# Evacuating the output before the next relu and squares, and starting the half-array work two items later

**Profile.** How to read it: one execution, slowest core, us unless ns; L and a number is a source line. 1 busy time by engine, 2 the same in 40 slices (tenths; PEclk the granted TensorE clock), 3 DMA queues, 4 the chain that set the end, 5 groups by cost and what they waited for, 6 DMA issues and landing times.

```text
span 1098.7 us, 25652 instructions
## 1 busy us (share of the span) xinstructions
PE 1050.9 (96%) x9368; PEld 949.2 (86%) x9368; DVE 900.8 (82%) x1461; ACT 905.9 (82%) x1748; POOL 837.3 (76%) x1222
## 2 busy tenths in 40 slices
PE   8899999999999999999999999999999999999998
PEld 8667988888999998888988888988998998888786
DVE  4786888888888888888888888888888888887866
ACT  3376888888888888888888888888888888888877
POOL 1775887887887887887887887887887888887840
PEclk9898999999999999999999999999999999999999
DMA  9700000000000000000000000000000000000000
GB/s 346 308 14 17 5 24 28 6 23 27 8 21 27 9 20 28 8 21 27 9 20 27 9 20 28 9 20 27 9 20 27 9 20 27 9 11 18 1 11 19
DMA packets 14875, 36.14 MB, mean 33 GB/s; under 512 B 1936, under 2 KB 10912, under 8 KB 14368
## 3 DMA queue, kind: packets, MB, share of 16 engines
q1 hardware_dynamic: 14752, 34.50, 9.1%
HBM read 23.40 MB, written 6.39 MB: 27 GB/s over the span
## 4 chain that ended last, share of the span: by engine, by line
PE 48%; ACT 24%; DVE 15%; issue 8%; DMA 2%; SPq 1%; POOL 1%; ACTq 0%; DVEq 0%; POOLq 0%
PE ps_o L759 11%; PE ps_h L714 11%; ACT sb_g_hi L1016 9%; DVE ps_h L1237 9%; PE ps_h L690 7%; PE ps_job L734 7%; PE ps_y L734 7%; ACT sb_square L1008 6%; ACT sb_square L1046 4%; DVE sb_g_lo L1222 2%; DVE sb_y_lo L1265 2%; ACT sb_out_ring L1062 2%; DVE sb_y L1260 1%; DMA sb_w_stage<-in_moe_w_out 1%; ACT sb_y_hi L1055 1%
## 5 line engine op out<-in xcount | busy, mean ns | idle before, releaser
L1368 POOL TENSOR_TENSOR sb_g_lo<-sb_square,sb_g_hi 128x500 fp32r<-128x500 f32 x376 | 479.6, 1275 | 31.3
L1237 DVE SCALAR_TENSOR_TENSOR ps_h<-sb_square,ps_h 128x500 f32<-128x500 f32 (+1 forms) x400 | 272.0, 680 | 88.4 <-ACT sb_square L1008 83.5
L1016 ACT ACTIVATE sb_g_hi<-ps_h 128x500 fp32r<-128x500 f32 (+1 forms) x400 | 236.3, 591 | 103.8 <-DVE ps_h L1237 103.7
L759 PE MATMUL ps_o<-sb_g_hi,sb_w_out_hi 64*128 64x500 f32 x746 | 290.5, 389 | 30.7 <-ACT sb_out_ring L1062 30.7
L1222 DVE SCALAR_TENSOR_TENSOR sb_g_lo<-ps_h,sb_g_hi 128x500 fp32r<-128x500 f32 (+1 forms) x400 | 270.8, 677 | 35.6 <-ACT sb_g_hi L1016 14.9
L714 PE MATMUL ps_h<-sb_y_hi,sb_w_in_hi 64*128 64x500 f32 x752 | 293.1, 390 | 0.4 <-DVE sb_g_lo L1222 0.3
L714 PE MATMUL ps_h<-sb_y_hi,sb_w_in_lo 64*128 64x500 f32 x752 | 290.2, 386 | 0.0
L714 PE MATMUL ps_h<-sb_y_lo,sb_w_in_hi 64*128 64x500 f32 x752 | 289.9, 386 | 0.0
L759 PE MATMUL ps_o<-sb_g_hi,sb_w_out_lo 64*128 64x500 f32 x746 | 287.5, 385 | 0.0
L759 PE MATMUL ps_o<-sb_g_lo,sb_w_out_hi 64*128 64x500 f32 x746 | 287.3, 385 | 0.0
L1227 DVE TENSOR_SCALAR sb_below<-ps_h 128x500 f32<-128x500 f32 (+1 forms) x376 | 252.6, 672 | 38.7 <-PE ps_h L690 38.7
(11 more groups left out here) (163 smaller groups left out, 2647.1 us busy)
## 6 DMA issues: line engine op xcount, KB each, us to landing
sb_q_ring<-in_q SPq DMA_DIRECT2D x25, 250.0 KB, 2.9
sb_kv_ring<-in_v SPq DMA_DIRECT2D x12, 512.0 KB, 14.3
out<-sb_out_ring SPq DMA_DIRECT2D x24, 250.0 KB, 2.1
sb_kv_ring<-in_k SPq DMA_DIRECT2D x11, 512.0 KB, 10.6
sb_probs_swap<-sb_probs_t SPq DMA_DIRECT2D x48, 95.7 KB
sb_w_stage<-in_moe_w_out SPq DMA_DIRECT2D x2, 1024.0 KB, 12.2
sb_w_stage<-in_moe_w_in SPq DMA_DIRECT2D x1, 1024.0 KB, 17.0
sb_w_in<-in_moe_w_in SPq DMA_DIRECT2D x1, 768.0 KB, 14.7
```

Of the source, the lines that this page charges most:

```text
L759: mm = pe.matmul(o_ps[:, 0:columns], weights, moving, start=(f == 0 and half == 0 and part == 0), stop=(f == TILES - 1 and half == 1 and p ...
L1016: nc.scalar.activation(g1_hi[:, place % SPLIT_RING, 0:width(n)], h1_bank(n, place), ACT.Relu).then_inc(g1_hi_ready, 1)
L1237: nc.vector.scalar_tensor_tensor(h, square1[:, place % WORK_RING, 0:width(n)], 1.0, h, ALU.min, ALU.add).then_inc(g1_summed, 1)
L1368: nc.gpsimd.tensor_tensor(g2_lo[:, place % SPLIT_RING, 0:columns], square, as_f32(hi), ALU.subtract).then_inc(g2_split, 1)
```

**Old kernel.**

- median of the runs: 1102.67 us
- the profiled execution's own time: 1100.79 us
- its span: 1098.7 us
- TensorE busy: 1050.9 us (96%)
- VectorE busy: 900.8 us (82%)
- ScalarE busy: 905.9 us (82%)
- GpSimd busy: 837.3 us (76%)
- evacuation of the output, L1062: x25, median 768 ns

**Computes.**

```
a2k = sm(agents, k)                # softmax over 12480 tokens, 49 agents, C = 128
x   = sm(q, agents) @ (a2k @ v)    # 12480 x 128
h   = x @ w_in                     # MLP1: 128 -> 2048
g   = where(h >= 1, h, where(h <= -1, 0, (h + 1) ** 2 / 4))
x   = g @ w_out                    # 2048 -> 128
h   = x @ w_in2                    # MLP2: 128 -> 2048
r   = maximum(h, 0)
out = (s * r * r + b) @ w_out2     # 2048 -> 128
```

**Patch.** ScalarE's evacuation of `o_ps` stands in the same step, but behind `round_g1` and ahead of the relu and both squares. The half-array form of the steps begins at item 26 instead of item 24: items 24 and 25, in which MLP2 has its first two items, use the whole array. The counts that pair the halves start two items later to match. In the step with the scores of a later chunk, the last of those small products stands ahead of the first product of the output instead of behind it.

```diff
--- before.py
+++ after.py
@@ -54,6 +54,9 @@
 FIRST_BANKS = 5
 
 FIRST_ITEMS = 24
+
+
+HALVES_FROM = FIRST_ITEMS + 2
 
 
 EARLY = 6
@@ -343,7 +346,7 @@
 
         def in_halves(i, j):
 
-            return FIRST_ITEMS <= i * TILES + j < ITEMS
+            return HALVES_FROM <= i * TILES + j < ITEMS
 
         def after_mlp1(i):
             return isinstance(i, int) and i >= CHUNKS
@@ -679,11 +682,11 @@
                 if half == 0 and part == 0:
                     if j == 0:
                         pe.wait_ge(probs_t_ready, i + 1)
-                    if j == 1 or n == FIRST_ITEMS + 1:
+                    if j == 1 or n == HALVES_FROM + 1:
                         pe.wait_ge(probs_swapped[phase], 32 * (len(range(phase, i + 1, CHUNKS_PER_TRIP)) - (phase == 0)))
                     pe.wait_ge(g1_split, h1_before(n))
                 if half == 1 and part == 0:
-                    pe.wait_ge(h1_half_done, n - FIRST_ITEMS + 1)
+                    pe.wait_ge(h1_half_done, n - HALVES_FROM + 1)
                 columns, rows = width(n), agent_rows[half]
                 weights = (m_hi, m_lo)[part][rows, j * 128:(j + 1) * 128]
                 moving = probs_swap[rows, phase, 0:columns] if odd else probs_t[rows, phase, 0:columns]
@@ -707,7 +710,7 @@
                     if n < H2_BANKS:
                         pe.wait_ge(g1_split, last_first(h2_ps[n]) + 1)
                 if half == 1 and part == 0:
-                    pe.wait_ge(h2_half_done, n + 1)
+                    pe.wait_ge(h2_half_done, n - (HALVES_FROM - TILES - MLP2_DELAY) + 1)
                 columns, rows = width(n), halves[half]
                 weights = (w_in2_hi, w_in2_hi, w_in2_lo)[part][rows, f * 128:(f + 1) * 128]
                 moving = (y_hi, y_lo, y_hi)[part][rows, place // TILES, 0:columns]
@@ -727,7 +730,7 @@
                         pe.wait_ge(g1_used, n)
                     pe.wait_ge(g1_split, n + 1)
                 if half == 1 and part == 0:
-                    pe.wait_ge(y_half_done, n - FIRST_ITEMS + LAG1 + 1)
+                    pe.wait_ge(y_half_done, n - HALVES_FROM + LAG1 + 1)
                 columns, rows, slot = width(n), halves[half], place % SPLIT_RING
                 weights = (w_out1_hi, w_out1_lo, w_out1_hi)[part][rows, f * 128:(f + 1) * 128]
                 moving = (g1_hi, g1_hi, g1_lo)[part][rows, slot, 0:columns]
@@ -838,8 +841,8 @@
                     score_half(i, phase, 1, 1)
                     h2_half(*at, 0, 2)
                     score_half(i, phase, 1, 2)
+                    score_half(i, phase, 1, 3)
                     o_half(*at, 0, 0)
-                    score_half(i, phase, 1, 3)
                 else:
                     h1_half(*at, 0, 0)
                     o_half(*before, 1, 1)
@@ -1031,6 +1034,14 @@
                     for lag in split_lags(i, j):
                         round_g1(i, phase, j, lag)
 
+                    if j == MLP2_DELAY + LAG2 - 1 and chunk(i, phase, -2)[2]:
+                        slot = (phase - 2) % IO_RING
+                        act.wait_ge(g2_used, (i - 1) * TILES)
+
+                        act.wait_ge(out_slot_free[slot], (turns + (phase - 2) // IO_RING) * 16 + 16)
+                        columns = width((i - 2) * TILES)
+                        nc.scalar.activation(out_ring[:, slot, 0:columns], o_ps[:, 0:columns], ACT.Identity, bias=bias_col[:], scale=s_b_cols[:, 0:1]).then_inc(out_ready, 1)
+
                     n2, place2, there2 = item(i, phase, j, TILES + MLP2_DELAY)
                     if there2:
                         act.wait_ge(h2_ready, n2 + 1)
@@ -1053,13 +1064,6 @@
                         columns = width(i * TILES - TILES)
                         act.wait_ge(y_ready, i)
                         nc.scalar.copy(y_hi[:, (phase - 1) % CHUNKS_PER_TRIP, 0:columns], y_sb[:, 0:columns]).then_inc(y_hi_ready, 1)
-                    if j == MLP2_DELAY + LAG2 - 1 and chunk(i, phase, -2)[2]:
-                        slot = (phase - 2) % IO_RING
-                        act.wait_ge(g2_used, (i - 1) * TILES)
-
-                        act.wait_ge(out_slot_free[slot], (turns + (phase - 2) // IO_RING) * 16 + 16)
-                        columns = width((i - 2) * TILES)
-                        nc.scalar.activation(out_ring[:, slot, 0:columns], o_ps[:, 0:columns], ACT.Identity, bias=bias_col[:], scale=s_b_cols[:, 0:1]).then_inc(out_ready, 1)
 
             all_iterations(iteration)
```

**Effect.** Change in run time: -3.2%.

The changed kernel takes 1066.37 us (1065.3 to 1067.74), the kernel before 1102.37 us (1098.84 to 1104.17) in the same comparison: a ratio of 0.9678, 95% interval 0.9651 to 0.9705, or 36.0 us less. The profiled execution of the changed kernel took 1066.97 us, with a span of 1064.8 us, 33.9 us shorter than before.

A forecast was written before the change was run, and what follows sets the result against it. TensorE was taken as held by ScalarE's evacuation, with ScalarE's chain perhaps bounding afterwards. A gain of 0.95 to 1.25 us times 23 gave 22 to 29 us, the two items under 1 us: 1078 us, range 1070 to 1088 us.

The forecast's parts named there:

- The direction and the mechanism: Whole kernel: TensorE is held by ScalarE's evacuation; moving it makes the kernel faster by over 0.5%, chance 0.90.
- the length of ScalarE's chain: ScalarE per chunk: about 39.6 us, with the new gap about 39.9, perhaps setting the pace; period 39.65 to 39.95 us.
- the two items that go back to the whole array: Items 24 and 25: same products in whole-array form, moving the time by less than 1 us.
- The wait goes: TensorE at each chunk's output: evacuation begins 1.49 us sooner, so nearly all of the 1.27 us idle time goes.
- The rival that gave no gain: ScalarE's queue: later squares starve VectorE and GpSimd, TensorE awaits their splits; about 1103 us; within 0.5%: chance 0.07.
- a gap of up to 0.3 us on ScalarE: ScalarE after the evacuation: sum ends at 635.8, while today the next rounding can follow at about 635.5.
- The last waits: The final evacuation waits, not priced apart: counted among 23 at a gain of 0.95 to 1.25 us each.
- one price for 23 waits: All evacuation waits of TensorE: a gain of 0.95 to 1.25 us times 23, 22 to 29 us.

**Why the prediction was wrong.**

The prediction was 1078 us, 1070 to 1088 us; the kernel takes 1066.37 us, 36.0 us less than before where 24.7 us were forecast. The direction and the mechanism were right, and two terms of the sum were mis-sized: the length of ScalarE's chain in a chunk, and the two items that go back to the whole array. The main cause of the gain is that TensorE no longer waits for the evacuation of the output: that wait went from 30.7 us to 1.5 us, and with the evacuation moved and the two items left in halves the kernel was 31.5 us faster (ratio 0.9723, 0.9704 to 0.9742). The rest, 3.2 us when measured alone, is the stretch of the two items that went back to the whole array, where the granted clock had fallen to half.

**The wait goes: right.** The prediction read from the timeline that TensorE stood idle for 1.27 us in each chunk of 40.9 us until the evacuation was done, that the evacuation could begin 1.5 us sooner, and that the move would close nearly all of it. The time of a chunk, from one evacuation to the next, fell from 40.888 to 39.623 us, 1.265 us. The rival that gave no gain, in which TensorE comes to wait for VectorE and GpSimd instead, didn't occur: in the steady part no product of TensorE has such a wait. That the place in the queue is what counts was shown by a third place: behind the relu and MLP1's squares the period was 40.374 us, with 15.3 us of waits. The order of the small score products had no part in it (39.627 us with the old order). The Trainium skill, in "Perfetto Trace Analysis", section "Matmuls", advises rotating independent products through different PSUM banks, so that an evacuation overlaps the next group's products. Here all chunks share one output bank, and the trace of the kernel before shows waits of 30.7 us for its evacuation; a second bank for the output was not tried, so no run here shows the advice at work.

**The length of ScalarE's chain: the first step that failed.** The prediction said that the later relu and squares leave a gap of up to 0.3 us on ScalarE, that ScalarE's chain "takes about 39.6 us" in a chunk without it, and that with the gap this chain, not TensorE, may set the pace, at 39.65 to 39.95 us. Two of the three parts held. The chain does set the pace: in the steady part of the changed kernel the chain that ended last runs over ScalarE and VectorE alone, and neither of them waits for TensorE any more. When two extra half-array products were added in each chunk, they took TensorE 0.39 us, but the chunk grew by 0.25 us, so TensorE had 0.14 us to spare. The gap came too: from one rounding of MLP1's activation to the next, the step with the evacuation takes 2.98 us instead of 2.63 us, 0.36 us more in the mean over 19 chunks. What was wrong is the 39.6 us, a remainder of 40.9 us less the 1.26 us that ScalarE waited for TensorE. The chain had lost more than that: by the two traces the step behind the evacuation fell from 3.71 to 2.32 us when TensorE no longer restarted late, and two later steps got shorter by 0.20 us together, 1.58 us in all. So the chain takes about 39.3 us without the gap (40.89 - 1.58, an estimate), and 39.62 us with it.

**The last waits: part of the same term.** The sum took one price for 23 waits. In the kernel before, the last two, past 1000 us, were 4.3 us together, and 0.7 us of them is left; the other 21 were 1.26 us each. By the traces the 21 full chunks gave 26.6 us and the rest of the run, apart from the two items, 5.0 us (1.49 + 1.49 + 2.01 + 0.05), together 31.6 us, against the 22 to 29 us forecast for all 23 waits.

**The two items: the second step that failed.** "The same products", the prediction said, and "less than 1 us". It was 3.52 us by the traces (17.39 against 13.87 us for the stretch around them) and 3.2 us when changed alone (ratio 0.9973, 0.9963 to 0.9984). The products are the same, but the clock wasn't. In the kernel before, from 92 to 96 us, TensorE had products of 64 and 49 rows with waits between them, often with nothing on the other half of the array since item 24 has no left-over products of an item before it. Then the granted clock fell from 1.00 to 0.50 at about 95.2 us and stayed there until about 102.0 us, and a product took 0.62 us instead of 0.39 us. With the whole array the clock stayed at 1.00, although there was a wait of 0.52 us there as well. The traces agree: in both with the two items in halves and nothing added the clock fell at this place, and in the five with the two items on the whole array it didn't. When nine extra whole-array products were put around the two items, still in halves, the clock also stayed at 1.00, and the stretch took 16.31 us instead of 17.36 us with 2.0 us more work. So at least 1.05 us of the 3.5 us are the clock. About 0.95 us were lost before it fell and belong to the half-array form with one half empty. How the other 1.5 us divide is open, because it isn't known how much of the extra products lay in waits. It is also open whether the waits or the idle half brought the clock down, because the extra products filled both.

The Trainium skill, in "TensorE: Matmul & The Clock Gate", section "What's actually happening", says that the clock has the two states 1.2 and 2.4 GHz and that "activity releases the throttle". The trace agrees on the two levels, 0.50 and 1.00. In this case the clock fell behind a stretch in which TensorE was busy 3.58 us of 3.96 us, but with part of the array's rows. The Trainium skill, on the same page, section "The mechanism", describes how products on different rows of the array overlap; the trace agrees: in the steady part of the kernel before, pairs of them start within 0.02 us of each other, and at item 24 it shows products that are left without a partner.

**What the page of the kernel before would have told.** The line of the granted clock had an 8 for 82 to 110 us, where the two items are. The clock over shorter stretches of that trace gives 6.8 us at half speed, and an estimate of some 3 us with it, since a spacing of 0.42 us between products on one half stood where 0.225 us is usual in the steady part (6.8 x (1 - 0.225 / 0.42) = 3.2 us). The change of the form was costed by counting products only.

**What is noise here.** The start of the profiled changed kernel, up to item 23, was 1.22 us longer than before; the change doesn't touch that part. The two parts of the change gave 31.5 us and 3.2 us alone, 34.7 us together; the 1.3 us that are missing to 36.0 us lie within the spread of the runs of the kernel before, 5.3 us.

**What to carry to other kernels.**

When the busiest engine stops once per tile for an evacuation, look in the other engine's queue for what stands ahead of it: moving one instruction ahead of three others won 31.5 us of 1102 us, and the two places further back that were measured cost 0.75 and 1.27 us in each chunk. To say what will bound the kernel afterwards, follow the loop of dependent instructions from one step to the next. Here ScalarE and VectorE set the pace together, at 39.62 us in a chunk, although they were busy 34.98 and 34.39 us of it and TensorE looked busy all the time. The period less one wait isn't the length of such a loop: the wait had also made later steps longer, by 0.3 us in all.

Where products switch to a part of the array, read the granted clock over the first items of the new form, and start it only where both halves have work.

**What was not expected of the hardware.**

The granted clock fell to 0.50 95 us into the kernel, for 6.8 us, with TensorE busy 3.58 of the 3.96 us ahead of it and often only half of the array's rows in use, and didn't fall in the same place with whole-array products, busy 2.49 of 3.01 us. Work that was thrown away, nine products of 128x500, kept it at 1.00 and shortened the stretch by 1.05 us.
